# Expert attention in units of one expert x 128 queries, with the hi and lo halves stacked in the contraction

## What was changed

A unit becomes one expert and 128 queries. The high part of q lies in 64 partitions and the low part in the other 64 (q_a), k in the same way (k_s), and q_b is q_a with the halves exchanged by two DMAs per expert. q_a x k_s is then high x high plus low x low, and q_b x k_s is the two cross products: two matmuls in place of three. There are still 24 units a batch, with the same 84 blocks of 128 keys; the order is (tile 5, tile 0) for two experts, (4, 1), (3, 2), and the same for the other two experts. The product with the values is one matmul of 128 output rows per block instead of two of 64. Tokens stay in natural order, with 6 tiles to finish instead of 12. Between the batches the next batch's first two score tiles, their maxima and exponentials and one transpose go ahead of the mixing, and three splits of the down-projection's weights (w2) go from the start of the MLP into batch 1's unit loop.

```diff
-ORDER = [11, 5, 10, 0, 9, 1, 8, 2, 7, 3, 6, 4]
-UNITS = NT * E // 2
+UNITS = NI * E
 QUADS = UNITS // 4
-
-
-def tile_pair(u):
-
-    return ORDER[2 * (u // 4) + u % 2], u % 4 // 2
-
-
-def key_blocks(t):
-
-    return t // 2 + 1
+TILES = [(5, 0), (4, 1), (3, 2)]
+FINISH = [5, 0, 4, 1, 3, 2]
+
+
+def tile_expert(u):
+
+    return TILES[u // 4 % 3][u % 2], 2 * (u // 12) + u % 4 // 2
+
+
+def key_blocks(i):
+
+    return i + 1
 ...
+        q_a = expert.place("q_a", [P, E, S], F32R)
+        q_b = expert.place("q_b", [P, E, S], F32R)
+        k_s = expert.place("k_s", [P, E, S], F32R)
 ...
+            def swap_halves(b, e):
+                sp.wait_ge(q_lo_made, b * E + e + 1)
+                for to, of in ((other(e), home(e)), (home(e), other(e))):
+                    sp.dma_start(q_b[to, e, :].bitcast(F32), q_a[of, e, :].bitcast(F32)).then_inc(swapped[e], 16)
 ...
-            for b in range(B):
-                batch_loads(b)
+            batch_loads(0)
+            for e in range(E):
+                swap_halves(0, e)
+            batch_loads(1)
             sp.wait_ge(wo_split, 1)
             prep_load(0)
             prep_load(1)
-            prep_load(2)
             sp.wait_ge(mixing_made, 1)
             for m in range(4):
                 w2_load(m)
-            prep_load(3)
-            prep_load(4)
+            for e in range(E):
+                swap_halves(1, e)
+            for i in range(2, 5):
+                prep_load(i)
 ...
-            def q_high(b, pair):
-
-                act.wait_ge(qk_done, b * 2 * GQK + (4 * pair + 2))
-                for par in range(2):
-                    r = slice(D * par, D * par + D)
-                    nc.scalar.activation(q_hi[r, pair, :, QT * par:QT * par + QT],
-                                         bank(q_bank(pair), 0, S)[r, :].rearrange("p (t q) -> p t q", t=NT), copy,
-                                         scale=SCALE).then_inc(q_hi_made, 1)
-
-            def k_high(b, pair, half):
-
-                t0, t1 = ((TA, S), (0, TA))[half]
-                act.wait_ge(qk_done, b * 2 * GQK + (4 * pair + 3 + half))
-                nc.scalar.activation(k_hi[:, pair, t0:t1], bank(k_bank(pair), t0, t1), copy).then_inc(k_hi_made, 1)
+            def q_high(b, e):
+                act.wait_ge(qk_done, b * 2 * GQK + (4 * (e // 2) + 2))
+                nc.scalar.activation(q_a[home(e), e, :], bank(q_bank(e // 2), 0, S)[home(e), :], copy, scale=SCALE
+                                     ).then_inc(q_hi_made, 1)
+
+            def k_high(b, e):
+                act.wait_ge(qk_done, b * 2 * GQK + (4 * (e // 2) + 4))
+                nc.scalar.activation(k_s[home(e), e, :], bank(k_bank(e // 2), 0, S)[home(e), :], copy
+                                     ).then_inc(k_hi_made, 1)
 ...
                     if 1 <= step < UNITS:
                         unit_exp(b, step)
-                if b == B - 1:
-                    act.wait_ge(qk_done, B * 2 * GQK)
-                    act.wait_ge(vproj_done, B * NI)
+                    if b == B - 1 and step in (14, 17, 20):
+                        w2_high((step - 14) // 3)
+                if b + 1 < B:
+                    local_exp(b + 1, 0)
+                    local_exp(b + 1, 1)
 ...
-            def q_low(b, pair):
-                for par in range(2):
-                    r = slice(D * par, D * par + D)
-                    dve.wait_ge(q_hi_made, b * 4 + (2 * pair + par + 1))
-                    nc.vector.scalar_tensor_tensor(
-                        q_lo[r, pair, :, QT * par:QT * par + QT],
-                        bank(q_bank(pair), 0, S)[r, :].rearrange("p (t q) -> p t q", t=NT), SCALE,
-                        q_hi[r, pair, :, QT * par:QT * par + QT], ALU.mult, ALU.subtract).then_inc(q_lo_made, 1)
-
-            def k_low(b, pair):
-                for i, (t0, t1) in enumerate(((TA, S), (0, TA))):
-                    dve.wait_ge(k_hi_made, b * 4 + (2 * pair + i + 1))
-                    nc.vector.tensor_tensor(k_lo[:, pair, t0:t1], bank(k_bank(pair), t0, t1), k_hi[:, pair, t0:t1],
-                                            ALU.subtract).then_inc(k_lo_made, 1)
+                nc.vector.tensor_tensor(gate_n[:], gate[:], gsum[:].unsqueeze(2).to_broadcast([P, NI, E]), ALU.mult
+                                        ).then_inc(gate_ready, 1)
+
+            def q_low(b, e):
+                dve.wait_ge(q_hi_made, b * E + e + 1)
+                nc.vector.scalar_tensor_tensor(q_a[other(e), e, :], bank(q_bank(e // 2), 0, S)[home(e), :], SCALE,
+                                               q_a[home(e), e, :], ALU.mult, ALU.subtract).then_inc(q_lo_made, 1)
+
+            def k_low(b, e):
+                dve.wait_ge(k_hi_made, b * E + e + 1)
+                nc.vector.tensor_tensor(k_s[other(e), e, :], bank(k_bank(e // 2), 0, S)[home(e), :],
+                                        k_s[home(e), e, :], ALU.subtract).then_inc(k_lo_made, 1)
 ...
+                        k_low(b, 2)
+                        k_low(b, 3)
                     if step % 4 == 2 and step >= 6:
                         expert_norm(b, step // 4 - 1)
+                    if b == B - 1 and step in (14, 17, 20):
+                        w2_low((step - 14) // 3)
 ...
+                        if step == UNITS + 1:
+                            local_max(b + 1, 0)
+                        if step == UNITS + 2:
+                            local_max(b + 1, 1)
 ...
             def unit_scores(b, u):
-                t, pair = tile_pair(u)
+                i, e = tile_expert(u)
                 if u >= 2:
                     pe.wait_ge(p_ready, b * UNITS + (u - 1))
-                if u == 0:
-                    pe.wait_ge(q_lo_made, b * 4 + 2)
-                    pe.wait_ge(k_lo_made, b * 4 + 2)
+                if u in (0, 2, 12, 14):
+                    pe.wait_ge(k_lo_made, b * E + e + 1)
+                    pe.wait_ge(swapped[e], 32 * (b + 1))
                 if u == 1:
-                    pe.wait_ge(q_lo_made, b * 4 + 4)
-                if u == 2:
-                    pe.wait_ge(k_lo_made, b * 4 + 4)
-                n = cuts(P * key_blocks(t))
+                    pe.wait_ge(q_lo_made, b * E + E)
+                if u == 3:
+                    pe.wait_ge(k_lo_made, b * E + E)
+                n = cuts(P * key_blocks(i))
+                q = slice(P * i, P * i + P)
                 for a, z in n:
-                    three(scores_of(u, a, z), q_hi[:, pair, t, :], q_lo[:, pair, t, :],
-                          k_hi[:, pair, a:z], k_lo[:, pair, a:z], True, (a, z) != n[-1])
-                a = P * (key_blocks(t) - 1)
-                mm(scores_of(u, a, a + P), ident_b[:], causal[:, t % 2, :], start=False, stop=True,
+                    mm(scores_of(u, a, z), q_a[:, e, q], k_s[:, e, a:z], start=True, stop=False, skip_group_check=True)
+                    mm(scores_of(u, a, z), q_b[:, e, q], k_s[:, e, a:z], start=False, stop=((a, z) != n[-1]),
+                       skip_group_check=True)
+                mm(scores_of(u, P * i, P * i + P), ident_b[:], causal[:], start=False, stop=True,
                    skip_group_check=True).then_inc(s_done, 1)
 ...
             def unit_values(b, u):
-                t, pair = tile_pair(u)
-                n = key_blocks(t)
+                i, e = tile_expert(u)
+                n = key_blocks(i)
                 pe.wait_ge(t_freed, b * len(uses) + use_end[u])
                 if u % 4 == 0 and u >= 8:
                     pe.wait_ge(y_ready, b * QUADS + (u // 4 - 1))
-                o = DV * (2 * (u % 2) + pair)
+                o = DV * (2 * (1 - u % 2) + e % 2)
                 for j in range(n):
-                    for par in range(2):
-                        last = mm(bank(quad_bank(u // 4), o, o + DV)[QT * par:QT * par + QT, :],
-                                  probsT[:, u % 2, P * j + QT * par:P * j + QT * par + QT],
-                                  v_exp[:, j, 2 * pair + par, :], start=(j == 0), stop=(j == n - 1))
+                    last = mm(bank(quad_bank(u // 4), o, o + DV), probsT[:, u % 2, P * j:P * j + P],
+                              v_exp[:, j, e, :], start=(j == 0), stop=(j == n - 1))
                 last.then_inc(pv_done, 1)
 
-            def finish_tile(b, n):
-                pe.wait_ge(y_ready, b * QUADS + (n // 2 + 1))
-                t = ORDER[n]
-                for par in range(2):
-                    r = slice(D * par, D * par + D)
-                    last = mm(bank(2 + par, 0, P), u_tok[r, t, :], y_all[r, n, :, :],
-                              start=(n == 0), stop=(n == NT - 1))
-                if n == NT - 1:
+            def finish_tiles(b, ns):
+                pe.wait_ge(y_ready, b * QUADS + 4 + ns[-1] // 2)
+                for n in ns:
+                    i = FINISH[n]
+                    last = mm(bank(3, 0, 2 * P), u_tok[:, i, :], y_all[:, i, :, :], start=(n == 0), stop=(n == NI - 1))
+                if NI - 1 in ns:
```

(121 more changed lines are left out.)

30 lines of the change are left out of this document (5 added, 25 removed).

## What the kernel has to compute

```python
# 2 batches, 768 tokens. Stage 1: local attention plus block summaries, 8 heads of 64 -> x (2, 768, 512)
for e in range(4):                       # stage 2: four experts, causal attention of 64 wide each
    q, k, v = x @ wq[e], x @ wk[e], x @ wv[e]
    scores = np.where(causal, -1e9, scale * (q @ k.transpose(0, 2, 1)))
    a = softmax(scores)
    ye = a @ v @ wo[e]
    out += gate_e * ye                   # weight of expert e: softmax over the top 2 of x @ w_gate, else 0
# stage 3: token mixing u = x + (x^T U V)^T of rank 32, then u + relu(u @ w_ch1) @ w_ch2, 512 -> 2048 -> 512
```

## Baseline

| | |
|---|---|
| time, median of 3 | 494.82 us (493.26 to 494.83) |
| profiled execution, its own time | 493.61 us, span 491.8 us |
| busy share of the span: TensorE, VectorE, ScalarE, GpSimd | 95%, 39%, 34%, 14% |
| mean granted TensorE clock | 0.988 |
| 76 to 116 us, inside batch 0's unit loop: TensorE, VectorE, ScalarE busy | 39.84, 25.16, 24.38 us of 40 |
| 194 to 234 us, inside batch 1's unit loop: the same | 39.85, 17.88, 24.37 us of 40 |
| 116 to 132 us, from batch 0 to batch 1: TensorE busy | 12.07 us of 16 |
| 256 to 262 us, start of the MLP: TensorE and VectorE busy | 2.73 and 6.00 us of 6 |
| in the chain that ended last, the first 768-key unit: maximum, exponential | 0.97, 0.91 us |

### Profiler output for the unedited kernel

The page is one execution under the profiler, slowest core; times in us unless marked ns, Lnnn a source line. Parts: engine busy times, 40 slices in busy tenths (PEclk is TensorE's granted clock), DMA queues, the critical chain, the costliest instruction groups (busy, mean ns, idle before and its releaser), DMA issues.

```text
span 491.8 us, 8355 instructions
## 1 busy us (share of the span) xinstructions
PE 465.6 (95%) x3428; PEld 387.3 (79%) x3428; DVE 192.2 (39%) x435; ACT 167.3 (34%) x373; POOL 70.2 (14%) x70
## 2 busy tenths in 40 slices
PE   0899999999599999999997999999999999999996
PEld 0788988876488988887786888888888888888885
DVE  7877364772347645354044434231011111111110
ACT  1575236562377325566041222222111112111112
POOL 6687100000000340000052443000000000000000
PEclk9999999999889999999998999999999999999999
DMA  9983505000234350000012141000200001100002
GB/s 236 248 222 103 156 0 167 3 3 1 54 88 110 113 205 1 1 1 3 1 44 84 65 171 44 23 1 1 85 1 0 0 1 39 48 0 0 1 0 85
DMA packets 24085, 29.65 MB, mean 60 GB/s; under 512 B 14464, under 2 KB 14464, under 8 KB 24048
## 3 DMA queue, kind: packets, MB, share of 16 engines
q1 hardware_dynamic: 23376, 26.43, 18.3%
q0 software_dynamic: 672, 2.70, 1.9%
HBM read 25.97 MB, written 3.15 MB: 59 GB/s over the span
## 4 chain that ended last, share of the span: by engine, by line
PE 91%; DVE 4%; DMA 2%; ACT 2%; issue 1%; SPq 0%; ACTq 0%
PE ps L916 23%; PE ps L917 21%; PE ps L918 21%; PE ps L981 5%; PE ps L871 5%; PE ps L968 4%; PE ps L898 3%; PE ps L991 2%; PE ps L884 2%; PE ps L910 2%; DMA kT<-in_k_cols 1%; PE ps L995 1%; PE ps L874 1%; PE ps L958 1%; DVE v_sums L627 1%
## 5 line engine op out<-in xcount | busy, mean ns | idle before, releaser
L780 DVE SCALAR_TENSOR_TENSOR h_lo<-ps,h_hi 128x512 fp32r<-128x512 f32 x48 | 33.1, 690 | 139.7 <-ACT h_hi L532 139.0
L532 ACT ACTIVATE h_hi<-ps 128x512 fp32r<-128x512 f32 x48 | 28.8, 600 | 142.0 <-PE ps L918 141.7
L918 PE MATMUL ps<-h_hi,w2b_lo 128*128 128x512 f32 x156 | 61.4, 393 | 0.0
L917 PE MATMUL ps<-h_lo,w2b_hi 128*128 128x512 f32 x156 | 61.3, 393 | 0.0
L916 PE MATMUL ps<-h_hi,w2b_hi 128*128 128x512 f32 x156 | 60.7, 389 | 0.0
L871 PE MATMUL ps<-k_win,q_bd 128*128 128x120 f32 x192 | 29.4, 302 | 16.5 <-DVE k_win L634 11.6
L732 DVE TENSOR_REDUCE neg_max<-ps 128x1 f32<-128x768 f32 (+5 forms) x48 | 29.6, 620 | 32.7 <-PE ps L958 32.6
L871 PEld LDWEIGHTS ps<-k_win,q_bd 128*128 128x128 f32 x192 | 26.9, 215 | 17.6 <-issue 17.2
L917 PE MATMUL ps<-y_lo,wf_hi 128*128 128x512 f32 x96 | 38.1, 397 | 0.0
L916 PE MATMUL ps<-y_hi,wf_hi 128*128 128x512 f32 x96 | 38.0, 396 | 0.0
L918 PE MATMUL ps<-y_hi,wf_lo 128*128 128x512 f32 x96 | 38.0, 395 | 0.0
(11 more groups left out here) (138 smaller groups left out, 924.8 us busy)
## 6 DMA issues: line engine op xcount, KB each, us to landing
v_win<-in_v_rows SPq DMA_DIRECT2D x24, 195.0 KB, 2.9
stage<-in_w_up SPq DMA_DIRECT2D x8, 512.0 KB, 3.6
w_stage<-in_w_down SPq DMA_DIRECT2D x16, 256.0 KB, 3.8
kT<-in_k_cols SPq DMA_DIRECT2D x8, 400.0 KB, 5.4
q_bd<-in_q_tiles SPq DMA_DIRECT2D x48, 64.0 KB, 3.8
vT<-in_v_cols SPq DMA_DIRECT2D x8, 384.0 KB, 5.7
out_t<-out_sb SPq DMA_DIRECT2D x12, 256.0 KB, 2.0
stage<-in_w_in POOLq DMA_DIRECT2D x4, 386.0 KB, 4.9
```

Of the source, the lines that this page charges most:

```text
L532: nc.scalar.activation(h_hi[:, n % 2, :], bank(4 + n % 2), ACT.Relu).then_inc(h_hi_made, 1)
L780: nc.vector.scalar_tensor_tensor(h_lo[:, n % 2, :], bank(4 + n % 2), 0.0, h_hi[:, n % 2, :], ALU.max, ALU.subtract).then_inc(h_ready, 1)
L917: mm(out, w_hi, x_lo, start=False, stop=False, skip_group_check=True)
L918: return mm(out, w_lo, x_hi, start=False, stop=stop, skip_group_check=True)
```

## Timing with the edit

New time over old: 0.9718, so faster.

The changed kernel takes 479.83 us (median of 4, 479.27 to 482.06), the kernel before 494.32 us: a ratio of 0.9718, with a 95% interval of 0.9681 to 0.9755. It is faster by 14.5 us, and stands 14.8 us above the 465 us forecast.

The account below looks back on a forecast made before the run. TensorE was taken to bound the kernel in both unit loops, which would then run into their own cycle of scores, maximum and exponential. Sum: 494.8 - 19 - 8 - 3 - 3 + 3 = about 465 us, range 456 to 474.

Parts of the forecast that it names:

- the 19 us that the unit loops were to give: Both batches' unit loops: an estimated 31 us a loop instead of 41, minus 19 us in all.
- What a score product costs: Scores in the unit loops: dropping one of three products removes 24.7 us of TensorE over both batches, not all given back.
- What a full-width value pass costs: Values in the unit loops: half of 672 passes remain, each maybe above a half's 45 ns; 5 to 12 us saved.
- The cycle that was to limit the loops: Unit loops: wide unit's scores, maximum, exponential, then scores two units later; some 2.75 us a pair against 2.3 of TensorE work.
- The copies ahead of the loop: Before the first unit: k copied in 64-partition pieces, twice the ScalarE and VectorE work; plus 3 us over both batches.
- The exchange of q's halves by DMA: Before the unit loops: the swaps of q should land behind the second projection group; no time of their own in the sum.
- The finish of the tiles: After each unit loop: TensorE's 5.9 + 3.9 us a batch falls to about 5 us, minus 8 us.
- The start of the MLP: At the MLP's start: the 3.3 us wait for VectorE, busy with w2 splits, goes; minus 3 us, the loop taking some back.
- the boundary: Between the batches: most of the 4.7 us wait for the first exponentials goes, minus 3 us.
- the loops with their copies: Unit loops and the k copies ahead of them: minus 19 us and plus 3 us, -16 together.
- the rest: Outside the loops: finish of the tiles minus 8 us, batch boundary minus 3, MLP's start minus 3; -14 together.

## Review

### Why the prediction was wrong

The direction was right and the time was not: 465 us forecast, with 456 to 474, and 479.83 us measured. The step that failed is the 19 us that the unit loops were to give. In the trace batch 1's loop lost 0.5 us (43.6 to 43.1) and batch 0's grew by 2.5. The main cause of the measured time is that the two changes to the loops' matmuls nearly cancelled, and that the gain of 14.5 us came from around them. Dropping the third score product was worth 7.0 us, the full-width value passes cost 4.9. With both put back in their old sizes the changed kernel took 482.18 us: 12.2 us of the 14.5 are there without them. The 2.4 us that they still gave together do not show in the loops' own times, where a longer halt at the start and a fall of the clock stand against them.

**What a score product costs: mis-sized, the term that failed most.** The prediction took the busy time of one product's row, 24.7 us over both batches, as what would go. That row adds up 64 matmuls of 386 ns from entry to exit, while the next one of 320 to 384 columns enters 0.14 to 0.18 us later. The chain gives 4.4 to 4.6 us a loop, about 9 in all, and with a third product put into the changed kernel it took 486.85 us, 7.0 more. The Trainium skill's page Perfetto Trace Analysis, section Identifying the Most-Contended Engine, says that matmul busy share is not a good measure of how close a kernel is to the roofline, because pipelined instructions look smaller in the trace. The trace agrees that busy time of matmuls misleads, but here it misleads upward: the row is almost three times the time that the product took.

**What a full-width value pass costs: wrong in its sign.** The prediction counted 5 to 12 us saved for half as many passes. A pass of 64 output rows is 35 ns of the chain and one of 128 rows 107 ns, three times as much, so half as many passes cost more. With three score products in both, the changed kernel's loop at full clock took 44.6 us with half-width passes and 46.6 with full-width ones, and the passes were 13.4 and 17.8 us of its chain. The 107 ns hardly move between 65 moving columns (0.62 us for 6) and the 128 of a transpose (0.66 us for 6), so the moving columns do not set them; what these passes share is a stationary operand of 128 columns. That its load is the price is argued from this, and no run changed it alone. The Trainium skill's page TensorE: Matmul & The Clock Gate, section LDWEIGHTS (loading the stationary operand), gives such a load as columns / 1.2 ns, by which 128 columns are an estimated 107 ns and 64 columns 53 ns. The trace's distance between full-width passes agrees, at 107 ns; its 35 ns between half-width passes, which use two halves of the array in turn, are under that.

**What the prediction did not have: a price for changing width.** The first score product after half-width passes took 0.35 to 0.37 us, after full-width ones 0.20 to 0.23, on spans of 320 to 384 keys. So full-width passes give back part of what they cost. With half-width passes in the changed kernel it took 474.9 us, only 4.9 less, although the value group's row fell by 13.8 us; with full-width passes in the kernel before, that took 497.2 us, 2.8 more. The Trainium skill's page TensorEngine Tiling (Array Packing), section Key Properties, says that changing the tiling mode drains TensorE. The trace agrees in that the next matmul after such a change takes some 0.15 us more; no run shows whether a drain is what takes them.

**The cycle that was to limit the loops: not what limits them.** The prediction let the loops run into scores, maximum, exponential and the next scores, at 31 us a loop instead of 41. A loop took 43.6 us before and 43.1 after. With the maximum cut to 128 keys the kernel took 478.81 us, 1.0 less, which is inside the scatter. TensorE was busy for 40.78 of the 43.15 us of batch 1's loop: its own order of work fills the loop, but for a halt at its start.

**The copies ahead of the loop: right; their effect on the clock was missing.** They were put at 3 us over both batches. TensorE's halt there grew from 0.25 to 1.9 us a loop, 3.3 us in all. In the profiled run the clock fell as well: after a stretch with 2.51 us of work in 4.50, the granted clock was 0.53 over 6 us, and batch 0's loop was 3 us longer than batch 1's. No run tried the copies by themselves; their part is read from the trace alone. The exchange of q's halves by DMA was to land in time, and did: TensorE's list of waits has none for it.

**The finish of the tiles: right.** Minus 8 us was forecast. With small products and single transposes put back the kernel took 490.2 us, 10.4 more, and its trace shows 8.5.

**The start of the MLP: right in size; the boundary: half of it.** Minus 3 us each was forecast. The boundary went from 16.5 to 10.7 us, of which the finish is some 4.4, and the end of batch 1 to the MLP from 30.7 to 23.3, of which the finish is some 4.1. That leaves 1.3 and 3.2 us. At the boundary a wait of 2.4 us stayed where there had been one of 3.9. At the MLP's start the wait for h_lo fell by 3.1 us, as forecast. Two more things were not forecast: a new wait of 1.1 us for y_lo, and the clock. The 12 products after the old wait took 4.4 us at a granted clock of 0.61, and the same 12 take 2.8 us at 1.00. No run tried the new order at the boundary or the moved w2 splits by themselves.

In sum: -16 was forecast for the loops with their copies, and the traces show +2.0; -14 for the rest, and they show -15.3, of which 13.1 lie at the boundary and at the end of batch 1. The others, 1.2 us of them ahead of the first projections, were not forecast, and no run tried them.

The clock also limits what small differences between kernels can say. Four executions of the changed kernel took 479.27 to 482.06 us, with mean granted clocks of 0.988 and 0.981 in these two.

### What to carry to other kernels

Price a matmul that is to go by the distance to the next one's start, or by its piece of the chain, and never by its row's busy time, which here was almost three times too large. Halving the number of passes can lose time where each then holds twice the stationary columns: 24 passes of 64 rows took 0.85 us and 12 of 128 rows 1.29. Weigh against this that the first matmul after the half-width ones took some 0.15 us more. Group matmuls of one shape; twelve times two small products and a transpose in turn cost 8.2 us, twice as much as wide products and transposes in groups.

### What the hardware showed that was not expected

A half-width fp32 pass (64 output rows, 65 moving columns) costs 35 ns among its kind and a full-width one 107 ns. A change from half to full width costs about 0.15 us at the next matmul. A transpose costs 0.11 us among its kind and 0.26 us between products of half the rows. A fall of the granted clock followed the halt at a loop's start in some loops and not in others: in batch 0 of the changed kernel (0.53 over 6 us), in batch 1 of the one with a third product (0.72 over 6 us) and of the one with half-width values (0.66 over 5 us), but not in batch 1 of the changed kernel (1.00 over 6 us), although TensorE had stood still for 1.4 to 2.0 us of some 4.6 in each of them. In the kernel before, whose halt there was 0.25 us, neither loop saw a fall. With the short maximum batch 0's loop kept its clock and took 42.9 us, and batch 1's did not (0.72 over 6 us) and took 44.2.
